# Softmax steps joined, and the second pair's weight sums, rounding and low parts moved, in an attention and two-MLP kernel

**Profiler page.** One profiled execution on the slowest core, in us unless ns is written; L12 is line 12 of the kernel. 1 busy time (PEld: TensorE's weight loads), 2 busy tenths in 40 slices (PEclk: granted clock), 3 DMA queues, 4 the chain that ended last, 5 costly groups with the idle time before them and its releaser, 6 DMA issues.

```text
span 958.3 us, 18424 instructions
## 1 busy us (share of the span) xinstructions
PE 936.3 (98%) x6835; PEld 891.4 (93%) x6835; DVE 733.1 (76%) x1189; ACT 477.5 (50%) x971; POOL 287.4 (30%) x328
## 2 busy tenths in 40 slices
PE   8889999999999999999999899999999999999998
PEld 7878999999999999999999899999999998999997
DVE  5898795777967769767549877899867898866665
ACT  6656544444444444444454656445566436544441
POOL 4687320002200021000055353255362275233300
PEclk9999999999999999999999999999999999999999
DMA  8961421103311033020031322222522222322201
GB/s 171 234 156 33 99 52 34 38 15 89 72 29 46 14 95 64 20 52 2 20 130 45 112 67 67 66 68 80 194 81 65 86 76 76 129 72 67 67 23 66
DMA packets 157264, 71.23 MB, mean 74 GB/s; under 512 B 92900, under 2 KB 146680, under 8 KB 157176
## 3 DMA queue, kind: packets, MB, share of 16 engines
q1 hardware_dynamic: 153032, 69.03, 26.9%
q10 hardware_dynamic: 4144, 1.03, 0.7%
HBM read 60.60 MB, written 9.44 MB: 73 GB/s over the span
## 4 chain that ended last, share of the span: by engine, by line
PE 85%; DVE 9%; issue 4%; ACT 2%; DVEq 0%; POOL 0%; POOLq 0%; ACTq 0%
PE banks L1586 25%; PE banks L1533 19%; PE banks L1518 18%; PE banks L1647 14%; PE banks L1499 2%; PE banks L1483 2%; PE banks L1475 1%; DVE pos L1187 1%; PE banks L1470 1%; PE banks L1613 1%; DVE wst L1227 1%; PE banks L1487 1%; PE banks L1504 1%; DVE g1lo L1194 1%; DVE tops_front L1222 1%
## 5 line engine op out<-in xcount | busy, mean ns | idle before, releaser
L1647 PE MATMUL banks<-wo,g 128*128 128x512 f32 x648 | 155.3, 392 | 0.8 <-DVE yacc L1289 0.7
L1586 PE MATMUL banks<-tops_front,wst 128*128 128x384 f32 x864 | 153.4, 334 | 1.1 <-DVE g2f L1269 1.1
L1586 PEld LDWEIGHTS banks<-tops_front,wst 128*128 128x128 f32 x864 | 150.0, 188 | 1.7 <-DVE g2f L1269 1.7
L1647 PEld LDWEIGHTS banks<-wo,g 128*128 128x128 f32 x648 | 120.6, 188 | 26.6 <-DVE yacc L1289 3.0
L1533 PE MATMUL banks<-g1hi,W_front 128*128 128x288 f32 x640 | 145.1, 303 | 0.0
L1518 PE MATMUL banks<-xhi,W_front 128*128 128x288 f32 x640 | 139.9, 296 | 0.0
L1187 DVE SCALAR_TENSOR_TENSOR pos<-neg,coef,pos 128x288 f32<-128x288 f32 x128 | 75.2, 588 | 74.9 <-ACT neg L866 74.7
L1586 PE MATMUL banks<-tops_back,wst 128*128 128x384 f32 x648 | 118.8, 336 | 0.0
L1586 PEld LDWEIGHTS banks<-tops_back,wst 128*128 128x128 f32 x648 | 114.0, 188 | 2.8 <-ACT snap L926 0.2
L865 ACT ACTIVATE pos<-banks 128x288 f32<-128x288 f32 x128 | 52.0, 406 | 128.0 <-PE banks L1518 127.7
L1533 PEld LDWEIGHTS banks<-g1hi,W_front 128*128 128x128 f32 x640 | 107.4, 189 | 2.1
(11 more groups left out here) (157 smaller groups left out, 1875.5 us busy)
## 6 DMA issues: line engine op xcount, KB each, us to landing
wst_raw<-in_moe_w_gate_dram SPq DMA_DIRECT2D x36, 256.0 KB, 3.4
wst_raw<-in_moe_w_val_dram SPq DMA_DIRECT2D x36, 256.0 KB, 4.3
wo_raw<-in_moe_w_out_dram SPq DMA_DIRECT2D x36, 256.0 KB, 4.5
x_scratch<-xbuf SPq DMA_DIRECT2D x8, 576.0 KB, 3.4
xn<-x_scratch SPq DMA_DIRECT2D x3, 1536.0 KB, 6.7
out_dram<-yacc SPq DMA_DIRECT2D x18, 256.0 KB, 2.0
vwin<-in_v_dram SPq DMA_DIRECT2D x90, 51.0 KB
W_raw<-in_moe_w_in_dram SPq DMA_DIRECT2D x16, 256.0 KB, 4.9
```

The costliest lines, as they stand in the source:

```text
L1586: last = pe.matmul(bank[:, 0:TH], w, x, start=starts and t + j == 0, stop=(t == 1 and j == 2), skip_group_check=not starts)
L1647: last = pe.matmul(y_b[r % 2][:, :], g, wo[n % 2][:, c, w, :], start=(c == 0 and j == 0), stop=(c == 1 and j == 2))
```

**Starting point.**

| what | number |
| --- | --- |
| profiled execution | 960.16 us, span 958.3 us |
| TensorE matmul busy | 936.3 us (98%) |
| VectorE busy | 733.1 us (76%) |
| ScalarE busy | 477.5 us (50%) |
| GpSimd busy | 287.4 us (30%) |
| stretch 520 to 540 us: TensorE busy, VectorE busy, granted clock | 16.74 us, 19.99 us, 0.91 |
| stretch 540 to 556 us: TensorE busy, VectorE busy, granted clock | 16.00 us, 12.77 us, 1.00 |
| GpSimd's eight sums for pair 1 | start 526.24 us, last begins 534.31 us and takes 1.46 us |
| the eight sums for pair 2, steps of 0.74 to 0.94 us | start 557.74 us, end 564.25 us |
| ScalarE rounding of one half of a pair's weights (L912) | 1703 ns mean, 36 times |

**Reference program.**

```python
s = scale * np.matmul(qq, kk.transpose(0, 1, 3, 2))
s = s - np.max(s, axis=-1, keepdims=True)
a = np.exp(s)
a = a / (np.sum(a, axis=-1, keepdims=True) + 1e-09)
return np.matmul(a, vv)
...
h = x @ w_in
g = np.maximum(h, 0.0) + alpha * np.minimum(h, 0.0)
return (g @ w_out).astype(np.float32)
...
rms = np.sqrt(np.mean(x * x, axis=-1, keepdims=True) + 1e-06)
xn = x / rms * rms_g
g = xn @ w_gate
silu = g * (1.0 / (1.0 + np.exp(-g)))
val = xn @ w_val
return (silu * val @ w_out).astype(np.float32)
```

**Modification.** Three things are moved; nothing is computed otherwise.

- The second part of each B and F step comes on VectorE ahead of the chunk's low part, right behind the first part, but for chunk 1 of the first block (the first scores).
- GpSimd waits for the last chunk's low part of the first MLP before it forms the sums for pair 1.
- In pair 0, ScalarE rounds the gate half of pair 1's weights behind the snapshots of steps k=2 and k=3 (before: ahead of them), and VectorE takes its low part behind `product(0, 1)` (before: ahead of `combine(0, 1)`).

```diff
@@ gpsimd
             token_sums(0)
+            pool.wait_ge(s_glo, C1 * NB1 + BEGUN)
             weight_sums(1)
@@ scalar, pair(n)
-                if n == 0:
-                    weight_hi(1, 0)
...
                 if more:
-                    if n > 0:
-                        weight_hi(n + 1, 0)
+                    weight_hi(n + 1, 0)
                     weight_hi(n + 1, 1)
@@ vector, pair(n)
-                    if more:
+                    if more and n > 0:
                         weight_lo(n + 1, 0)
...
                 product(n, 1)
+                if n == 0:
+                    weight_lo(1, 0)
                 if more:
                     weight_lo(n + 1, 1)
@@ vector, first_mlp
+                    apart = start and c == 1
+                    if not apart:
+                        finish_steps(group, 2 * c + 1)
                     chunk_lo(b, half, c)
-                    finish_steps(group, 2 * c + 1)
+                    if apart:
+                        finish_steps(group, 2 * c + 1)
```

**Predicted.** The prediction took TensorE to bound the kernel nearly everywhere: 4.4 us gained at the end of the first MLP less 2.1 us of new waiting at pair 1, net 2.3 us faster, gives 961.7 us, range 959.7 to 964.0.

**Outcome.** New time over old: 0.9948, so faster.

The kernel takes 958.16 us (median of 20 runs) against 962.95 us for the kernel before (20 runs beside them): a ratio of 0.9948, 95% interval 0.9936 to 0.9961, or 4.8 us faster. The profiled execution after took 957.44 us, with a span of 955.6 us.

The account below looks back on a forecast made before the run.

Parts of the forecast that it names:

- the right gain at the end of the first MLP: End of the first MLP: without pair 1's sums beside VectorE, a 2.9 us wait and 1.5 us behind it go, 4.4 us gained.
- a zero that wasn't one: Softmax steps: joining them should do nearly nothing, in the first block or the later ones.
- 1.5 us of half-speed matmuls: Behind the 2.9 us wait at the end of the first MLP: twelve matmuls take 3.11 us against 1.62, gaining 1.5 us.
- the new waiting at the start of pair 1: Start of pair 1: a serial chain of about 9.4 us against TensorE's 7.3 us of steps, about 2.1 us lost.
- The forecast's worse case: Gaps at pair 1 bring the lower clock, sums delay pair 0's snapshots by 2 us: 966 us; chance of slower 0.12.
- swapping a low part with the step behind it leaves the bank's release where it was: First block: VectorE runs unbroken up to the late banks, so release stays; the low part comes some 3 us later at most.
- TensorE never waits in the later blocks: Later blocks: TensorE doesn't wait there, so the joined softmax steps should do nearly nothing.

**Why the prediction was wrong: the right gain at the end of the first MLP, and a zero that wasn't one.**

**The main cause.** The change takes 4.8 us off (ratio 0.9948, 0.9936 to 0.9961) because it makes VectorE wait less for GpSimd in two places, and TensorE was waiting for VectorE in both: its longest wait in the first block fell from 4.00 to 3.14 us, and the one of 2.9 us at the end of the first MLP is gone. The forecast was 2.3 us, all of it from the moved weight work. With the weight work moved alone the kernel took 960.96 us against 963.65 (ratio 0.9972, 2.7 us); with the softmax steps joined alone, 959.87 (ratio 0.9958, 4.0 us). The second part was put at nothing, and that is the step that failed. The two add up to 6.7 us, more than the whole, and their intervals overlap, so which is the larger isn't settled.

**Right: the end of the first MLP.** The prediction said that without pair 1's sums beside it VectorE would save some 4.5 us there, which would remove a wait of 2.9 us and 1.5 us of half-speed matmuls behind it, 4.4 us in all. The trace after has no such wait, low parts of 0.45 us instead of 0.97 to 0.99, and granted clock 1.00 instead of 0.91 in the stretch. VectorE saves 4.2 us up to the last chunk's low part, and pair 0's first long run of matmuls starts at 534.48 us instead of 539.56: 5.1 us earlier, of which 0.7 had been gained before, so 4.4. That the half speed made up 1.5 us of this is less sure. With the F steps alone joined and the weight work as before, the clock stayed at 1.00 behind the same wait, yet from the wait's end to pair 0 it took 5.4 us against 5.6 before, since TensorE then waited 0.77 us for the next low part. So with the sums beside it VectorE holds TensorE nearly as long at full clock; the 4.4 us came out because moving the sums takes away the slow clock and VectorE's delay at once. That the 1.5 us, put down to the clock alone, filled the sum was partly luck.

**Right: pair 1.** The prediction put the new waiting at the start of pair 1 at 2.1 us, from the serial roundings, low parts and the product that frees a bank. The trace after shows 0.54 us for the low part and 1.03 us for the product, 1.6 us of waiting. By the starts of the matmuls 2.1 us are lost: of the 4.4 us gained at pair 0's start, 2.3 are left at its down products, the net that was forecast. The forecast's worse case, that these gaps bring the lower clock, showed in the profiled run with the weights moved alone: 0.89 between 545 and 560 us.

**Wrong: "swapping a low part with the step behind it leaves the bank's release where it was".** This took VectorE's durations as fixed, so that two operations in the other order take as long together. They don't while GpSimd is subtracting weights beside it. The first of the first block's four F steps (sums and division of a softmax) shows it. Before, on VectorE's timeline:

```profile
48.33 0.44 DVE L1158 TENSOR_REDUCE sums<-sm 96x2 f32<-96x288 f32 x1
48.69 0.77 DVE L1160 TENSOR_REDUCE sums<-sm 96x6 f32<-96x612 f32 x1
49.39 0.90 DVE L1194 TENSOR_TENSOR g1lo<-pos,g1hi 128x288 fp32r<-128x288 f32 x1
50.22 0.70 DVE L1075 TENSOR_SCALAR sums<-sums 96x8 f32<-96x8 f32 x1
50.95 0.20 DVE L1077 RECIPROCAL rsum<-sums 96x8 f32<-96x8 f32 x1
51.19 1.05 DVE L1079 TENSOR_TENSOR sm<-sm,rsum 96x612 f32<-96x612 f32 x1
52.16 0.97 DVE L1082 TENSOR_TENSOR sm<-sm,rsum 96x288 f32<-96x288 f32 x1
53.06 0.97 DVE L1187 SCALAR_TENSOR_TENSOR pos<-neg,coef,pos 128x288 f32<-128x288 f32 x1
```

and after:

```profile
48.41 0.44 DVE L1156 TENSOR_REDUCE sums<-sm 96x2 f32<-96x288 f32 x1
48.77 0.77 DVE L1158 TENSOR_REDUCE sums<-sm 96x6 f32<-96x612 f32 x1
49.58 0.24 DVE L1073 TENSOR_SCALAR sums<-sums 96x8 f32<-96x8 f32 x1
49.85 0.20 DVE L1075 RECIPROCAL rsum<-sums 96x8 f32<-96x8 f32 x1
50.08 1.05 DVE L1077 TENSOR_TENSOR sm<-sm,rsum 96x612 f32<-96x612 f32 x1
51.06 0.44 DVE L1080 TENSOR_TENSOR sm<-sm,rsum 96x288 f32<-96x288 f32 x1
51.42 0.98 DVE L1192 TENSOR_TENSOR g1lo<-pos,g1hi 128x288 fp32r<-128x288 f32 x1
52.33 0.97 DVE L1185 SCALAR_TENSOR_TENSOR pos<-neg,coef,pos 128x288 f32<-128x288 f32 x1
```

The operations are the same. Lines 1194, 1075 and 1082 of the first fence (low part, guard addition, last multiplication) are lines 1192, 1073 and 1080 of the second. Before they take 0.90, 0.70 and 0.97 us; after 0.98, 0.24 and 0.44. From the step's first reduction to the next leaky-ReLU operation it is 4.73 us before and 3.92 after: 0.8 us. Not every step gains: the block's four take 4.73, 4.27, 4.72 and 4.65 us before and 3.92, 4.42, 3.92 and 4.36 after, 1.8 us less together. In the later blocks, with GpSimd idle most of the time, the guard addition takes 0.16 or 0.17 us and the last multiplication 0.45 in either order. The step stands on VectorE ahead of the next scores' reading, which frees the bank that TensorE's transposes wait for: that wait fell from 4.00 to 3.14 us and a later one from 1.76 to 0.42, while one between them rose from 0.54 to 0.90. The last down products of the first block start 1.6 us earlier.

**Shown to be GpSimd's doing.** With zeros written in place of GpSimd's subtractions (the low part of those weights left out), the low part took 0.44 us and the last multiplication 0.45 in the old order, the kernel took 953.23 us, and joining the steps gained nothing more (954.50 us, both profiled spans 951.8 us). The F step then takes 3.08 us in the old order and 3.19 joined: without the subtractions beside it, the new order is even a little longer. Whether it is GpSimd's reading or only its being busy that counts, this doesn't tell, since writing zeros takes less of both. With only the F steps joined the long wait fell to 3.20 us; with only the B steps (scores and maxima) joined it stayed at 4.00 us.

The page "SBUF — State Buffer" of the Trainium skill, section "SBUF: two separate sides", says that VectorE and GpSimd share one pair of ports as an exclusive lock, held for a whole instruction, and that VectorE needs it in a two-port mode or with two SBUF inputs against a GpSimd operation that reads SBUF. The traces agree as far as the waiting goes: the low part with two SBUF inputs grows from 0.44 to 0.98 us beside GpSimd's subtractions, while the masked addition that reads PSUM takes 0.78 us beside them and without them.

**Also wrong, smaller: that TensorE never waits in the later blocks.** Two of them show a transpose waiting, 0.41 us near 246 us and 0.44 near 372 us, where before there was one of 0.32. In three of four F steps of a later block the joined order takes 3.06 us where the old one took 2.93, and the reading that frees the bank comes behind it. In all, the later blocks give back 0.9 of the 1.6 us that the first block gains in the profiled pair; the added waits are 0.5 of that.

**What the traces don't account for.** The profiled pair differs by 2.7 us only; the medians differ by 4.8. The execution profiled before was a quick one: its 960.16 us lie below all 58 timed executions of that kernel (the lowest is 960.55). A second trace of the same first block, that of the kernel with the weight work moved alone, reaches the last down products at 102.47 us instead of 100.74, with clock 0.77 between 50 and 60 us and 0.88 in the next ten, where the one before had 0.83 and 1.00. Against that trace the kernel after gains 3.3 us in the first block and not 1.6. So the clock behind the long wait differs from execution to execution: it was 0.67, 0.69, 0.77 or 0.83 between 50 and 60 us in single traces, and 1.00 in the two with zeros. The prediction counted a clock loss only at the end of the first MLP.

The mean granted clock is 0.9933 over 23 runs of the kernel before and 0.9962 over the 20 after, timed in another group. Lost time taken as (1 - clock) times the span would be 6.4 us before and 3.6 after, 2.8 us less. That estimate is too high for the clock's share: where both kernels had a mean clock of 0.995, the medians are 963.05 us (five runs) and 959.07 (six), still 4.0 us apart. How the 4.8 us divide between clock and waits stays open.

**What to carry to other kernels.**

While GpSimd works on SBUF, VectorE's durations depend on what stands next to what: read them for each order with GpSimd busy, and don't call a swap on a saturated VectorE neutral because the sum of its operations is the same. Where TensorE waits for VectorE, first look for GpSimd work beside it that can run where VectorE has slack, and price what the moved work holds up later. A single profiled execution can be a quick one: set its time and its mean clock beside those of the other runs before taking the difference of two traces as the measure.

**What the runs showed of the hardware.**

The wait that GpSimd costs VectorE hardly depends on VectorE's own operation, but grows with GpSimd's. At the end of the first MLP of the kernel before, with GpSimd at work beside it, VectorE's timeline reads

```profile
521.13 1.27 DVE L1187 SCALAR_TENSOR_TENSOR pos<-neg,coef,pos 128x288 f32<-128x288 f32 x1
522.32 1.90 DVE L1233 TENSOR_TENSOR wst<-wst_raw,wst 128x896 fp32r<-128x896 f32 x1
524.14 1.27 DVE L1194 TENSOR_TENSOR g1lo<-pos,g1hi 128x288 fp32r<-128x288 f32 x1
...
528.84 1.61 DVE L1233 TENSOR_TENSOR wst<-wst_raw,wst 128x896 fp32r<-128x896 f32 x1
530.37 0.98 DVE L1187 SCALAR_TENSOR_TENSOR pos<-neg,coef,pos 128x288 f32<-128x288 f32 x1
...
532.68 0.97 DVE L1194 TENSOR_TENSOR g1lo<-pos,g1hi 128x288 fp32r<-128x288 f32 x1
```

The first three lines stand beside GpSimd operations of 384 columns (`token_sums`), the last three beside 256 (`weight_sums`). After the change, with GpSimd idle from 525.8 to 532.5 us, the same three forms take 0.51, 1.08 and 0.45 us. So the leaky-ReLU operation, a quarter of the weights' low part and a chunk's low part take 0.76, 0.82 and 0.82 us longer beside 384 columns and 0.47, 0.53 and 0.52 us longer beside 256, about in the ratio 384 to 256. Beside GpSimd's subtractions in the first block, even the guard addition of 96 x 8 elements went from 0.16 to 0.70 us, and a few operations right behind such a wait paid nothing (the last multiplication after, 0.44). Which of them is spared wasn't worked out.
